# k's second copy for the scores: made by ACT instead of by a transfer

### What is the reference?

```python
scores = scale * np.matmul(q, k.transpose(0, 1, 3, 2))
cum = np.cumsum(np.maximum(s, 0.0), axis=-1)
bias = -(cum[:, :, :, None] - cum[:, :, None, :])
scores = np.where(causal, -1000000000.0, scores + np.minimum(bias, 0.0))
attn = softmax(scores)
x = attn @ v
h = ((x @ w1) * (x @ w2)) @ w3 @ w_out
out = layernorm(h * softmax(h)) * g_ln @ w_out2
```

### Which lines change?

For the first two pairs ACT makes the copy behind its last two weight splits; for pairs 2 to 15 it makes it in slot 0 of the pair in front, behind that slot's exponentials. The transfer of the running rows stays.

```diff
@@ SyncE
             def load_kb(p, par):
                 e.wait_ge(prep_step, PREP * p + 1)
-                e.dma_start(kb[par][0:64, :, :].bitcast(f32), kst[par][0:64, :, :].bitcast(f32))\
-                    .then_inc(kb_loaded[par], 16)
                 e.dma_start(kb[par][64:KB, :, :].bitcast(f32), rel_rows[p]).then_inc(kb_loaded[par], 16)
@@ TensorE, scores
-                    e.wait_ge(kb_loaded[par], 32 * (i + 1))
+                    e.wait_ge(kb_copied, p + 1)
+                    e.wait_ge(kb_loaded[par], 16 * (i + 1))
@@ ScalarE
+            def copy_kb(p, par):
+
+                e.wait_ge(prep_step, PREP * p + 1)
+                e.activation(kb[par][0:64, :, :], kst[par][0:64, :, :].bitcast(f32), ACT.Copy).then_inc(kb_copied, 1)
+
@@ ScalarE, the opening's loop over weight chunks c
+                if c >= FT - 2:
+                    copy_kb(c - FT + 2, c % 2)
@@ ScalarE, pair
                     if u < 3:
                         exps(p, par, 4 + u)
+                        if u == 0 and before and more:
+                            copy_kb(p + 1, 1 - par)
```

More of the change, by code:

```diff
@@ L187, in attention_mlp @@
         rel_ready, relhi_ready, rello_ready, rel_stored = sem("rel_ready"), sem("relhi_ready"), sem("rello_ready"), sem("rel_stored")
-        kb_loaded, selq_copied = sems("kb_loaded", 2), sem("selq_copied")
+        kb_loaded, kb_copied, selq_copied = sems("kb_loaded", 2), sem("kb_copied"), sem("selq_copied")
         pool_step, consts_ready = sem("pool_step"), sem("consts_ready")
```

### What does the profiler show before the change?

The page is one execution under the profiler, slowest core; times in us unless marked ns, Lnnn a source line. Parts: engine busy times, 40 slices in busy tenths (PEclk is TensorE's granted clock), DMA queues, the critical chain, the costliest instruction groups (busy, mean ns, idle before and its releaser), DMA issues.

```text
span 754.5 us, 12729 instructions
## 1 busy us (share of the span) xinstructions
PE 736.4 (98%) x4790; PEld 672.5 (89%) x4790; DVE 357.1 (47%) x782; ACT 289.5 (38%) x639; POOL 220.2 (29%) x192
## 2 busy tenths in 40 slices
PE   9969999999999999999999999999899999999998
PEld 7848888988889999999999999999778888888886
DVE  5526667667763312302212123026765565655653
ACT  5217877788783222312222223123222233222331
POOL 4734899999960620000000000006600000000000
PEclk9979999999999999999999999999989999999999
DMA  7597787778630320000000000001000000000001
GB/s 224 164 257 242 164 210 179 193 191 202 178 112 1 115 110 1 1 1 0 0 0 0 0 0 0 0 1 45 11 7 22 28 14 28 23 18 28 14 28 43
DMA packets 26059, 53.82 MB, mean 71 GB/s; under 512 B 5168, under 2 KB 13360, under 8 KB 26032
## 3 DMA queue, kind: packets, MB, share of 16 engines
q1 hardware_dynamic: 26032, 53.47, 25.7%
HBM read 41.19 MB, written 7.55 MB: 65 GB/s over the span
## 4 chain that ended last, share of the span: by engine, by line
PE 87%; POOL 4%; DMA 2%; ACT 2%; issue 2%; SPq 1%; DVE 1%; DVEq 0%; POOLq 0%; ACTq 0%
PE ps L678 27%; PE ps L795 13%; PE ps L770 12%; PE ps L741 11%; PE ps L603 6%; PE ps L635 5%; PE ps L577 3%; PE ps L578 2%; PE ps L779 2%; PE ps L528 2%; DMA w_raw<-w_out 1%; PE ps L648 1%; POOL wb_lo L461 1%; DMA kraw<-kT 1%; ACT prob L852 1%
## 5 line engine op out<-in xcount | busy, mean ns | idle before, releaser
L678 PE MATMUL ps<-x_hi,wa_hi 128*128 128x384 f32 x384 | 128.7, 335 | 0.5 <-issue 0.5
L678 PE MATMUL ps<-x_hi,wa_lo 128*128 128x384 f32 x384 | 128.3, 334 | 0.0
L678 PE MATMUL ps<-x_lo,wa_hi 128*128 128x384 f32 x384 | 128.3, 334 | 0.0
L1103 DVE TENSOR_TENSOR ab<-a_sb,ps 128x384 f32<-128x384 f32 x48 | 26.6, 554 | 191.7 <-ACT a_sb L885 191.7
L852 ACT ACTIVATE prob<-prob,nmax 128x128 f32<-128x128 f32 (+2 forms) x144 | 82.7, 576 | 30.6 <-DVE nmax L1068 30.5
L459 POOL TENSOR_SCALAR wb_hi<-raw 128x1024 fp32r<-128x1024 f32 x4 | 5.4, 1344 | 243.4 <-PE ps L678 243.2
L678 PEld LDWEIGHTS ps<-x_hi,wa_hi 128*128 128x128 f32 x384 | 72.1, 188 | 0.7 <-issue 0.7
L678 PEld LDWEIGHTS ps<-x_lo,wa_hi 128*128 128x128 f32 x384 | 72.1, 188 | 0.0
L678 PEld LDWEIGHTS ps<-x_hi,wa_lo 128*128 128x128 f32 x384 | 72.1, 188 | 0.0
L885 ACT ACTIVATE a_sb<-ps 128x384 f32<-128x384 f32 x48 | 23.6, 492 | 124.9 <-PE ps L678 124.9
L500 POOL TENSOR_TENSOR st<-st,mhalf 128x1 f32<-128x1 f32 x18 | 9.9, 549 | 190.7 <-DVE st L1181 190.7
(11 more groups left out here) (130 smaller groups left out, 1518.5 us busy)
## 6 DMA issues: line engine op xcount, KB each, us to landing
qraw<-qT SPq DMA_DIRECT2D x32, 288.0 KB, 4.2
kraw<-kT SPq DMA_DIRECT2D x32, 288.0 KB, 4.5
kb<-kst SPq DMA_DIRECT2D x16, 288.0 KB
out<-osb SPq DMA_DIRECT2D x18, 256.0 KB, 2.0
vv<-v_main SPq DMA_DIRECT2D x16, 256.0 KB, 4.4
raw<-w SPq DMA_DIRECT2D x8, 512.0 KB, 6.0
w_raw<-w3T SPq DMA_DIRECT2D x7, 512.0 KB, 4.5
w_raw<-w_out SPq DMA_DIRECT2D x8, 256.0 KB, 5.1
```

Source lines behind the costliest of these rows:

```text
L678: mm = e.matmul(o, x[:, f, ws], y[:, k, :], start=(k == 0 and t == 0), stop=(k == KT - 1 and t == 2))
L1103: e.tensor_tensor(ab[:, f % 2, :], a_sb[:, f % 2, :], ps[:, 2 * (f % 2) + 1, 0:NT], ALU.mult)\
```

### How long did it take before?

| what | value |
|---|---|
| time, median of 3 runs | 754.22 us (753.41 to 757.23) |
| profiled execution: time, span | 756.2 us, 754.5 us |
| PE busy over the span | 736.4 us (98%) |
| DVE busy | 357.1 us (47%) |
| ACT busy | 289.5 us (38%) |
| POOL busy | 220.2 us (29%) |
| from 190 to 220 us (attention): PE, ACT, DVE, POOL | 29.82, 23.56, 20.27, 26.69 us of 30 |
| transfers `kb` from `kst`, issued by SP | 16 of 288 KB |

### What did the forecast say?

TensorE was taken to set the pace in attention, with ACT feeding it just in time. 754.2 us plus 14 x 1.1 = 15.4 us, with about 0 for transfers and opening, gave 769.6 us; predicted 769.5 us, range 764 to 774.

### What happened to the run time?

The kernel now needs 2.1% more time.

The kernel after took 770.63 us (median of 3 runs, 770.58 to 771.38) against 754.22 us before, a ratio of 1.0213 (95% interval 1.0193 to 1.0232). The spans of the two profiled executions are 768.9 and 754.5 us, 14.4 us apart. Attention, from the first matmul of scores to the first of the MLP, went from 59.85-226.74 us to 60.42-242.06 us: 166.89 to 181.64 us, 14.75 us longer. The rest kept its length.

The account below looks back on a forecast made before the run.

Parts of the forecast that it names:

- The main cause: Attention, slot 0 of pairs 1 to 14: the added ACT copy delays TensorE's transposes about 1.1 us a pair, 15.4 us.
- The transfers hide nothing: Attention: TensorE never waits for a transfer of k's copy, so removing the transfers gives back about 0.
- ACT's idle time can't pay: Ahead of slot 0's exponentials: ACT's idle 1.96 us a pair ends only with TensorE's scores, which move too; returns nothing.
- The size: Slot 0's added ACT copy: 1152 elements at 0.88 ns an element, estimated at 1.14 us.
- a slack of 0.05 us: Attention: the first copy of transposed probabilities ends at 215.00, TensorE's transposes need it at 215.05; slack 0.05 us.
- The opening: Opening: the two copies lie in ACT's waits for transfers (15.13 us before the split shown) and should cost nothing.
- The rival: Attention: TensorE reaches the transposes late enough that ACT's idle 1.96 us swallows the copy; 753 us; within 0.5%: 0.06.

### Why was the prediction right?

**The main cause.** 769.5 us were forecast and 770.63 us measured, and the mechanism was the one that was forecast. The loss is the time for which one more ACT instruction holds ACT between the exponentials of slot 0 and the copies of transposed probabilities, 1.06 us in each of 14 pairs, 14.8 us. TensorE's transposes wait for those copies and had no slack. With the 14 copies left out the kernel took 755.68 us, against 755.16 us before the change; with them put ahead of the exponentials, 755.72 us; with half their width, 8.0 us above the kernel before, which is 14 times the 0.57 us that ACT was then held. The length of attention shows the same in the profiles: 166.89 us before, 181.64 us after, 166.89 us with the 14 copies left out, 166.92 us with them ahead of the exponentials, 174.91 us with half their width.

**The transfers hide nothing.** It was forecast that removing them gives back about 0, because no wait of TensorE in attention names them. That held: with the transfers and the 14 copies both left out, the ratio to the kernel before was 1.0006 (0.999 to 1.0022). The DMA share of attention fell from 0.73 before to 0.58 in the kernel after, and nothing came of it.

**ACT's idle time can't pay.** The argument was that ACT's 1.96 us a pair end only when TensorE's scores come, so that idle time in front of the copy can't make up for work behind it. In the kernel after, ACT still idles 1.96 us there. With the same copy moved into that idle time, the wait shrinks to 0.91 us and the 15 us are gone.

**The size.** The copy was estimated at 1.14 us from ACT's own rows (0.88 ns for each further element) and took 1.15 us. Start to start it holds ACT only 1.06 us, since an instruction on ACT begins about 0.09 us before the end of the one ahead. Against that, the prediction counted on a slack of 0.05 us, from the end of the copy of transposed probabilities (215.00) to the transposes (215.05), and came to about 1.1 us. There is none: in the kernel after the transposes, which then wait, also start 0.06 us behind that copy's end (230.32 and 230.38), and with half the width the 0.57 us were lost in full. The two small errors cancel in part: 15.4 us were forecast, and 14 x 1.06 us makes 14.8 us. The spans differ by 14.4 us and the medians by 16.4 us, in a kernel whose runs before spread from 753.4 to 757.2 us; from 755.16 us, the median of 19 later runs of the kernel before, it is 15.5 us.

The Trainium skill, page "ScalarE: Activation LUTs", section "What ACT_TABLE_LOAD costs", gives 186 ns and 0.833 ns an element for an instruction with immediate scale and bias, and an overlap of about 93 ns back to back. As an estimate that makes 1146 ns for 1152 elements and 346 ns for 192. The traces agree: 1147 to 1152 ns were measured in the kernel after, and 345 to 350 ns with the copy cut into six instructions of 192.

**The opening.** The two copies there were to cost nothing. The first scores start 0.57 us later in the profile after (60.42 us), but with the same two copies they start at 59.3 us in the kernel with the copy ahead of the exponentials. Over all seven profiles, those without the two copies included, they start (59.30 to 61.25 us) in the same order as the last weight split but one (44.20 to 45.99 us); it stands ahead of the first copy, and the profiles show it waiting for its transfer. So what moves the opening lies ahead of the copies.

**The rival.** The strongest case for 753 us was that TensorE, whose busy time is modelled, reaches the transposes late enough for ACT's idle time to swallow the copy. It is ruled out: with half the width even 0.57 us a pair were lost in full.

### What carries over to other kernels?

Where the busiest engine gets its operands just in time from another, the feeder's average idle share doesn't price a new instruction (ACT was busy 38% of the span here); what counts is whether it stands in front of or behind the feeder's wait, seen from the operand that the busy engine needs next. In an in-order queue put it directly ahead of an instruction that waits anyway: here the same work cost 1.06 us a pair behind that instruction and nothing ahead of it. Before a transfer is replaced, look whether any wait of the critical engine ends with it; here none did, so there was nothing to win.

### What did the runs show that was not expected?

**With a somewhat longer wait TensorE lost clock.** From the exponentials of slot 0 in one pair to those in the next, the kernel before took 10.68 us. The kernel after, with a wait of 1.09 us a pair, took 11.74 us every time, and with half the width of the copy it was 11.25 us every time, both at a granted clock of 1.00 in attention. With a copy of the same width added to the kernel before, which held ACT 1.29 us and made TensorE wait 1.35 us, six of the 13 steps from copy to copy took 12.0 us and seven took 13.6 us; the clock was 1.00 in a stretch of the first kind and 0.86 in one of the second, and the time differed from run to run (774.62 to 784.5 us). With the copy cut into six instructions, a wait of 1.56 us on the weight load, every step took 13.6 to 13.7 us, the clock was 0.88 from the first copy to the last, and the loss doubled, from 21.1 to 41.5 us. So a pair lost the time of the wait, or that and some 1.5 us more, and the loss of a repeated stall need not grow in proportion to its length. These kernels differ in more than the length of the wait; what makes the clock fall in one pair and not in another isn't shown.

**A copy that did not overlap.** The copy added to the kernel before, from partitions 0-31 to 96-127, held ACT 0.23 us longer than the one from 0-63 to 0-63, though it was as wide and took 1.16 us: ACT began it 0.21 us after the start of the read of the accumulator, not 0.10 us, and went on only after its end. It differed in its partitions, in their number and in that it signalled no semaphore; which of these did it stays open.

**Instructions of ACT have a fixed part.** Six of 192 elements held ACT 1.51 us, one of 1152 only 1.06 us, so each of the five further instructions cost 0.09 us.
